# A retention kernel with folded expert weights: y's eviction and q's decay ahead of the scaling of k, and scores made directly ahead of their round's products

## The chip, the cores and the metric

The kernel runs on one core of one Trainium2 chip. The metric is the device time of one execution in microseconds (us). The kernel before takes 896.17 us (median of 3 runs, 893.97 to 897.81).

## The reference

q, k and v are 4 x 8 x 768 x 64 (batch, heads, tokens, head width), all fp32. For each head, with decay g = 1 - 2^(-5-h), a state of 64 x 64 is carried through the tokens: `state = g * state + outer(k[t], v[t])`, and `y[t] = scale * q[t] @ state`. The y of all heads, 3072 tokens x 512, goes through two layers without activation functions:

```
h   = ((x @ w1) * (x @ w2)) @ w3        # 512 -> 1024
x2  = h @ w_out                          # 1024 -> 512
out = maximum(x2 @ m1, x2 @ m2, x2 @ m3) @ m_out   # 512 -> 768 -> 512
```

## The kernel before

**Arithmetic.** Large products are made in three passes: an operand is split into a high part (ScalarE copies it to fp32r) and a low part (VectorE subtracts, `minus`, line 1020), and TensorE adds hi*hi, hi*lo and lo*hi (`three`, lines 579 to 582). The attention's own products are plain fp32 (each is two matmul records in the trace).

**Stages in order of time.** (1) *Fold*: w3 @ w_out is made in eight steps of K (`fold_step`), each of 24 matmuls of 128x512. For a step, ScalarE makes `fold_hi` (`fold_high`, line 795), VectorE makes `fold_lo` (`fold_low`, line 1051), in two buffers each; the result's eight banks are copied to `wf_stage` and stored by ScalarE's own queue (lines 815 to 820). Between the steps, both engines prepare the first four *pieces* of w1 and w2: a piece has 11 steps on VectorE (`piece_step`: 4 sums and 7 low parts) and 7 copies on ScalarE (`split_piece`). Before, iteration k of the fold (k = 2 to 5) holds all 11 steps of piece k-2. (2) *Attention*: 12 rounds, 6 chunks of 128 tokens for each of two pairs of batches. (3) *Up1*, the first layer's products by a seven-product scheme (`up_projection(up1)`, from line 727), then the folded matrix, up2 and the output. Stages from up1 on are bound by TensorE.

**A round i of attention.** `scores(i)` (line 601): k by q for two batches b, into banks 0 to 3, 16 products (32 records). VectorE multiplies them by the decay mask (`mask`, line 1069, 4 operations) into `probs`; GpSimd multiplies q by its decay in place, one operation for each b (line 571), once the scores that read the undecayed q are done. `attend(i)` (line 617): the state by the decayed q (line 634, called the inter products here; not in rounds 0 and 6), probs by v into y (line 649), and the new contribution to the state, dstate (line 665; not in rounds 5 and 11). dstate needs k by token (`kt_sb`, two buffers) scaled in place by its decay: GpSimd scales b = 0 in one operation (line 561), ScalarE b = 1 in eight (line 830), both named `decay_k`. VectorE then updates the state (`new_state`, line 1077), and ScalarE evicts y's two banks (`evict_y`, line 833). attend(i) may not begin before y of round i-1 is evicted (the wait at line 623 stands ahead of all its products). In rounds 6 to 11, ScalarE also issues two stores after each of the two evictions (line 847).

**The order, written out by hand.** TensorE: scores(0), then for each i scores(i+1), attend(i) (lines 671 to 675). ScalarE, for each i: decay_k of round i+1, some of pieces 4 and 5, evict_y(i) (lines 878 to 889). GpSimd: decay_k(0), then q's decay of round i, decay_k of round i+1 (lines 564 to 575). VectorE: mask(0), then mask(i+1), four piece steps, new_state(i). After the last rounds, ScalarE and VectorE make the items of up1's first batch: `difference` (line 1096), `split_item` and `low_item`, with evict_y(11) between split_item 2 and 3.

**Loads.** SP's queue (lines 382 to 429) loads in a fixed order. kt of round i+2 is issued after dstate(i); k, q and v are waited for in the same way. Piece 3 lies in the place of `kt_sb[1]`, and kt of round 1 waits until it is used up.

Of the kernel before, what the change touches and what calls it, by code (L numbers as in the profile page):

```python
# [18 lines left out]
CHUNKS = SEQ // P  # L19
# [5 lines left out]
ROUNDS = BATCH // 2 * CHUNKS  # L25
# [14 lines left out]
PRODUCTS = 7  # L40
# [93 lines left out]
def build(nc, qkv, tables, fold, w12, m, mo, out):  # L134
    ctx = ExitStack()
    with ctx:
# [33 lines left out]

        raw_at = [45056, 32768, 86016, 32768, 45056, 59392] + [66560, 70656] + [84992, 89088] * 4 + [84992]
        piece_raw = [tile(f"piece_raw{i}", R + a, [4, 2 * P]) for i, a in enumerate(raw_at)]
        sum_at = [[30720, 31744, 90112]] * 4 + [[63488, 64512, 65536]] * 2 + [[74752, 75776, 76800]] * 2 + [[93184, 94208, 95232]] * 9
        piece_sum = [[tile(f"piece_sum{i}_{j}", R + a, [2 * P]) for j, a in enumerate(sum_at[i])] for i in range(17)]
# [57 lines left out]
        scores_done, masked, y_done, x_evicted = sem("scores_done"), sem("masked"), sem("y_done"), sem("x_evicted")  # L234
# [6 lines left out]
        sums_made, piece_hi_done, piece_split = sem("sums_made"), sem("piece_hi_done"), sem("piece_split")  # L241
# [70 lines left out]
        PIECE_STEP = (3, 4, 5, 6, 8, 9, 10)  # L312
        STEPS = 11
# [2 lines left out]
        GRANULE_STEPS = 5  # L316

        ROUND_STEPS = 4

        def wait_granule(engine, g):  # L320

# [34 lines left out]
        def _(sp):  # L356
            def load_fold(k):
                if k == 0:
                    sp.dma_start(fold_raw[0][:, 0:HEAD], fold[0, :, 0:HEAD]).then_inc(head_loaded, 16)
                    sp.dma_start(fold_raw[0][:, HEAD:], fold[0, :, HEAD:]).then_inc(fold_loaded[0], 16)  # L360
                    return
                if k >= 3:
                    sp.wait_ge(fold_split, k - 3 + 2)
                sp.dma_start(fold_raw[k % 3][:, :], fold[k]).then_inc(fold_loaded[k % 3], 16)

            def load_w12(p):
                sp.dma_start(piece_raw[p][:, :, :], w12[p]).then_inc(piece_loaded[p], 16)

            def load_k(i):
                sp.dma_start(k_sb[i % 2][:, :, :], qkv[i, 1]).then_inc(k_loaded[i % 2], 16)  # L370

            def load_q(i):
                sp.dma_start(q_sb[i % 3][:, :, :], qkv[i, 0]).then_inc(q_loaded[i % 3], 16)

            def load_v(i):
                sp.dma_start(v_sb[i % 2][:, :, :], qkv[i, 2]).then_inc(v_loaded[i % 2], 16)

            def load_kt(turn):
                i = CHUNKS * (turn // 5) + turn % 5
                sp.dma_start(kt_sb[turn % 2][:, :, :], qkv[i, 3]).then_inc(kt_loaded[turn % 2], 16)  # L380
# [6 lines left out]
            load_fold(3)  # L387
            load_w12(2)
            load_fold(4)
            load_k(0)  # L390
            load_q(0)
            load_fold(5)

            sp.wait_ge(piece_split, PRODUCTS * 2)
            load_w12(3)
            load_w12(4)
            sp.dma_start(table[:, :], tables).then_inc(table_loaded, 16)
            load_k(1)
            load_q(1)
            load_fold(6)  # L400
            load_v(0)
            load_kt(0)
            load_fold(7)
            load_q(2)
            load_v(1)

            sp.wait_ge(piece_split, PRODUCTS * 4)
            load_kt(1)

            sp.wait_ge(fold_tile, K1)  # L410
            load_w12(5)
            sp.wait_ge(scores_done, 2)
            load_k(2)
            for i in range(ROUNDS):
                cb = i % CHUNKS
                turn = 5 * (i // CHUNKS) + cb
                if i + 3 < ROUNDS:
                    sp.wait_ge(scores_done, 2 * (i + 2))
                    load_k(i + 3)
                    if cb > 0:  # L420
                        sp.wait_ge(inter_done, turn)
                    load_q(i + 3)
                if i + 2 < ROUNDS:
                    sp.wait_ge(y_done, 2 * (i + 1))
                    if cb < CHUNKS - 1:
                        sp.wait_ge(dstate_done, turn + 1)
                    load_v(i + 2)
                    if cb < CHUNKS - 1 and turn + 2 < 10:
                        load_kt(turn + 2)
# [109 lines left out]
            for n in range(24):  # L539
                k = n // 3  # L540
# [14 lines left out]
        @block.gpsimd  # L555
        def _(pool):
            def decay_k(turn):
                pool.wait_ge(kt_loaded[turn % 2], 16 * (turn // 2 + 1))
                k = kt_sb[turn % 2][:, 0].rearrange("p (h d) -> p h d", h=HEADS)
                kdec = table[:, MASK_COLS + QDEC_COLS:MASK_COLS + QDEC_COLS + HEADS].unsqueeze(2)  # L560
                nc.gpsimd.tensor_tensor(k, k, kdec.to_broadcast([P, HEADS, DH]), ALU.mult)\
                    .then_inc(k_decayed0, 1)

            pool.wait_ge(table_loaded, 16)
            decay_k(0)
            for i in range(ROUNDS):
                cb = i % CHUNKS
                if cb > 0:
                    for b in range(2):
                        pool.wait_ge(scores_done, 2 * i + b + 1)  # L570
                        nc.gpsimd.tensor_tensor(q_sb[i % 3][:, b], q_sb[i % 3][:, b],  # L571
                                                table[:, MASK_COLS:MASK_COLS + QDEC_COLS], ALU.mult)\
                            .then_inc(q_decayed, 1)
                if i + 1 < ROUNDS and (i + 1) % CHUNKS < CHUNKS - 1:
                    decay_k(5 * ((i + 1) // CHUNKS) + (i + 1) % CHUNKS)

        @block.tensor
        def _(pe):
# [22 lines left out]
            def scores(i):  # L601
                pe.wait_ge(k_loaded[i % 2], 16 * (i // 2 + 1))
                pe.wait_ge(q_loaded[i % 3], 16 * (i // 3 + 1))
                for b in range(2):
                    if i == 0:
                        pe.wait_ge(wf_copied, 2 * b + 2)
                    else:
                        pe.wait_ge(masked, 4 * (i - 1) + 2 * b + 2)
                    for pair in range(PAIRS):
                        cols = slice(pair * P, (pair + 1) * P)  # L610
                        for odd in range(2):
                            rows = slice(odd * DH, (odd + 1) * DH)
                            mm = nc.tensor.matmul(bank[2 * b + odd][:, cols], k_sb[i % 2][rows, b, cols],
                                                  q_sb[i % 3][rows, b, cols], start=True, stop=True)
                    mm.then_inc(scores_done, 1)
# [52 lines left out]
                                                      start=True, stop=True)  # L668
                    mm.then_inc(dstate_done, 1)

            scores(0)
            for i in range(ROUNDS):
                if i + 1 < ROUNDS:
                    scores(i + 1)
                attend(i)

            def product(u, q, n):
# [104 lines left out]
        def _(act):  # L782
# [3 lines left out]
            def split_piece(p, k):  # L786

                n = PIECE_ORDER[k]
                act.wait_ge(piece_loaded[p], 16)
                if k >= 3:  # L790
                    act.wait_ge(sums_made, 4 * p + (1, 2, 3, 4)[k - 3])
                copy(piece_hi[p][:, n], piece_item(p, n).rearrange("p (j c) -> p j c", j=2))\
                    .then_inc(piece_hi_done, 1)
# [14 lines left out]
            fold_high(1)  # L808
            for k in range(2, K1):
                fold_high(k)  # L810
                if k < 6:
                    for n in range(PRODUCTS):
                        split_piece(k - 2, n)

            for i in range(K1):
                act.wait_ge(fold_tile, i + 1)
# [60 lines left out]

            decay_k(0)
            for i in range(ROUNDS - 1):
                if (i + 1) % CHUNKS < CHUNKS - 1:  # L880
                    decay_k(5 * ((i + 1) // CHUNKS) + (i + 1) % CHUNKS)
                for k in range(2 * PRODUCTS):
                    step = STEPS * (k // PRODUCTS) + PIECE_STEP[k % PRODUCTS]
                    if ROUND_STEPS * i <= step < ROUND_STEPS * (i + 1):
                        split_piece(4 + k // PRODUCTS, k % PRODUCTS)
                if i == CHUNKS:

                    act.wait_ge(piece_split, PRODUCTS * 6)
                evict_y(i)
            act.wait_ge(dstate_done, 10)  # L890
            split_item(up1, 0, 0)
            split_item(up1, 0, 1)
            split_item(up1, 0, 2)
# [124 lines left out]
        def _(dve):  # L1018
# [43 lines left out]
            fold_low(1)  # L1062
            for k in range(2, K1):
                fold_low(k)
                if k < 6:
                    for n in range(STEPS):
                        piece_step(k - 2, n)

            def mask(i):
                for b in range(2):  # L1070
# [113 lines left out]
            dve.wait_ge(table_loaded, 16)  # L1184

            dve.wait_ge(piece_split, PRODUCTS * 4)
            mask(0)
            for i in range(ROUNDS - 1):
                mask(i + 1)
                for step in range(2 * STEPS):  # L1190
                    if ROUND_STEPS * i <= step < ROUND_STEPS * (i + 1):
                        piece_step(4 + step // STEPS, step % STEPS)
                if i == ROUNDS - 2:
                    difference(up1, 0, 0)
                    difference(up1, 0, 1)
                new_state(i)
# [158 lines left out]
```

## Time and profile before

| what | value |
|---|---|
| median of 3 runs | 896.17 us |
| the profiled execution's own time | 890.74 us |
| its span | 888.9 us |
| PE busy | 849.9 us, 96% |
| DVE busy | 517.4 us, 58% |
| ACT busy | 260.5 us, 29% |
| POOL busy | 37.5 us, 4% |

The span is what the trace covers, and the profiled execution's time is 1.8 us more. PE is TensorE, DVE is VectorE, ACT is ScalarE, POOL is GpSimd and SP is SyncE; a q behind a name is the engine's queue of issues. Times are microseconds from the span's start. Busy PE is a sum of modelled durations that overlap, so that a row's length is a little more than its share of a dense stretch: starts are subtracted where lengths are wanted.

### The profile page before, as it was taken

To read this page: it belongs to the slowest core of one execution; us is meant where nothing else is said; L and a number is where in the kernel's file an instruction comes from. 1 tells how busy PE (TensorE), PEld (TensorE's weight loads), DVE (VectorE), ACT (ScalarE), POOL (GpSimd) and SP (SyncE) were. 2 spreads that over 40 slices of the span, in tenths; PEclk is the share of its full clock that TensorE was granted. 3 is DMA by queue.
4 is the path that set the end of the run, shared out by engine and by line. 5 is a ranking of instruction groups with operands and counts; after the bars stand their busy time and mean duration, and the time that the engine had idled before them with its cause. 6 is when DMAs were issued, how large, how long until landed. Compare 5 with 4: busy or idle time off the path is not lost.

```text
span 888.9 us, 13886 instructions
## 1 busy us (share of the span) xinstructions
PE 849.9 (96%) x5656; PEld 814.6 (92%) x5656; DVE 517.4 (58%) x929; ACT 260.5 (29%) x512; POOL 37.5 (4%) x34
## 2 busy tenths in 40 slices
PE   7887877999999999989999999999999999999998
PEld 6677776999999999989999999999999999988886
DVE  4746647687576584645666265685685685652220
ACT  4543525122131130314555330030030031223231
POOL 0013433000000000000000000000000000000000
PEclk9999989999999999999999999999999999999999
DMA  8757793213113022554666520021021021335531
GB/s 330 292 222 265 254 328 102 84 55 123 70 39 143 36 72 83 163 181 135 204 207 186 182 107 36 36 101 42 36 106 37 36 106 37 141 114 169 174 113 71
DMA packets 48510, 115.97 MB, mean 130 GB/s; under 512 B 3904, under 2 KB 28480, under 8 KB 46528
## 3 DMA queue, kind: packets, MB, share of 16 engines
q1 hardware_dynamic: 40768, 109.86, 34.9%
q10 hardware_dynamic: 7680, 5.24, 1.8%
q8 instruction: 44, 0.72, 0.3%
q14 instruction: 18, 0.15, 0.0%
HBM read 75.24 MB, written 39.85 MB: 129 GB/s over the span
## 4 chain that ended last, share of the span: by engine, by line
PE 87%; DVE 4%; DMA 3%; ACT 3%; issue 1%; ACTq 1%; POOL 1%; SPq 0%; DVEq 0%
PE bank L580 28%; PE bank L582 28%; PE bank L581 28%; DMA kt_sb<-qkv 3%; PE bank L649 2%; ACT fold_hi L784 1%; PE bank L634 1%; ACT kt_sb L830 1%; DVE w_lo L1020 1%; DVE xs_lo L1020 1%; ACTq L820 1%; POOL q_sb L571 1%; PE bank L665 1%; ACTq L847 1%; ACT x_out L784 1%
## 5 line engine op out<-in xcount | busy, mean ns | idle before, releaser
L580 PE MATMUL bank<-xs_hi,m_hi 128*128 128x384 f32 x504 | 168.8, 335 | 2.4 <-DVE v_temp L1132 2.4
L582 PE MATMUL bank<-xs_hi,m_lo 128*128 128x384 f32 x504 | 168.4, 334 | 0.0
L581 PE MATMUL bank<-xs_lo,m_hi 128*128 128x384 f32 x504 | 168.3, 334 | 0.0
L580 PE MATMUL bank<-xs_hi,w_hi 128*128 128x384 f32 x448 | 150.2, 335 | 3.5 <-DVE xs_lo L1020 2.8
L582 PE MATMUL bank<-xs_hi,w_lo 128*128 128x384 f32 x448 | 149.7, 334 | 0.0
L581 PE MATMUL bank<-xs_lo,w_hi 128*128 128x384 f32 x448 | 149.6, 334 | 0.0
L1132 DVE TENSOR_TENSOR temp<-temp,bank 128x384 f32<-128x384 f32 x152 | 83.5, 553 | 70.4 <-PE bank L582 70.3
L1132 DVE TENSOR_TENSOR h_set<-h_set,bank 128x384 f32<-128x384 f32 x140 | 77.5, 553 | 60.1 <-PE bank L582 59.1
L580 PEld LDWEIGHTS bank<-xs_hi,m_hi 128*128 128x128 f32 x504 | 94.6, 188 | 3.7 <-DVE v_temp L1132 3.7
L581 PEld LDWEIGHTS bank<-xs_lo,m_hi 128*128 128x128 f32 x504 | 94.6, 188 | 0.0
L582 PEld LDWEIGHTS bank<-xs_hi,m_lo 128*128 128x128 f32 x504 | 94.6, 188 | 0.0
L784 ACT ACTIVATE h_set<-bank 128x384 f32<-128x384 f32 x56 | 27.5, 491 | 212.4 <-PE bank L582 212.4
L580 PE MATMUL bank<-hh_hi,wf_hi 128*128 128x384 f32 x256 | 86.3, 337 | 2.8 <-DVE wf_lo L1020 2.8
L580 PEld LDWEIGHTS bank<-xs_hi,w_hi 128*128 128x128 f32 x448 | 84.1, 188 | 4.9 <-DVE xs_lo L1020 3.8
L582 PE MATMUL bank<-hh_hi,wf_lo 128*128 128x384 f32 x256 | 86.3, 337 | 0.0
L581 PE MATMUL bank<-hh_lo,wf_hi 128*128 128x384 f32 x256 | 86.1, 336 | 0.0
L581 PEld LDWEIGHTS bank<-xs_lo,w_hi 128*128 128x128 f32 x448 | 84.1, 188 | 0.0
L582 PEld LDWEIGHTS bank<-xs_hi,w_lo 128*128 128x128 f32 x448 | 84.1, 188 | 0.0
L1020 DVE TENSOR_TENSOR hh_lo<-h_raw,hh_hi 128x768 fp32r<-128x768 f32 x32 | 30.7, 958 | 57.6 <-ACT hh_hi L784 57.5
L1020 DVE TENSOR_TENSOR h_lo<-h_raw,h_hi 128x768 fp32r<-128x768 f32 x24 | 22.9, 958 | 63.1 <-ACT h_hi L784 63.1
L580 PE MATMUL bank<-mo_hi,h_hi 128*128 128x512 f32 x144 | 56.1, 389 | 0.0
L582 PE MATMUL bank<-mo_hi,h_lo 128*128 128x512 f32 x144 | 56.0, 389 | 0.0
(78 smaller groups left out, 1164.5 us busy)
## 6 DMA issues: line engine op xcount, KB each, us to landing
h_scratch<-h_set SPq DMA_DIRECT2D x56, 384.0 KB, 3.0
h_raw<-h_scratch SPq DMA_DIRECT2D x32, 384.0 KB, 3.7
h_raw<-h_scratch SPq DMA_DIRECT2D x8, 1152.0 KB, 6.2
k_sb<-qkv SPq DMA_DIRECT2D x12, 512.0 KB, 6.5
q_sb<-qkv SPq DMA_DIRECT2D x12, 512.0 KB, 6.7
v_sb<-qkv SPq DMA_DIRECT2D x12, 512.0 KB, 5.2
x_scratch<-x_out SPq DMA_DIRECT2D x8, 768.0 KB, 5.2
x_raw<-x_scratch SPq DMA_DIRECT2D x4, 1536.0 KB, 7.5
```

The source lines that it names most:

```text
L571: nc.gpsimd.tensor_tensor(q_sb[i % 3][:, b], q_sb[i % 3][:, b], table[:, MASK_COLS:MASK_COLS + QDEC_COLS], ALU.mult)\
L580: nc.tensor.matmul(dst, w_hi, v_hi, start=first, stop=False, skip_group_check=True)
L581: nc.tensor.matmul(dst, w_hi, v_lo, start=False, stop=False, skip_group_check=True)
L582: return nc.tensor.matmul(dst, w_lo, v_hi, start=False, stop=last, skip_group_check=True)
L634: mm = nc.tensor.matmul(bank[Y[odd]][g * DH:(g + 1) * DH, cols], state[rows, b, pair, :], q_sb[i % 3][rows, b, pair * P:(pair + 1) * P], s ...
L649: mm = nc.tensor.matmul(bank[Y[odd]][g * DH:(g + 1) * DH, cols], v_sb[i % 2][:, b, h * DH:(h + 1) * DH], probs[i % 2][:, b, odd, pair * P: ...
L665: mm = nc.tensor.matmul(bank[DSTATE][odd * DH:(odd + 1) * DH, cols], kt_sb[turn % 2][:, b, h * DH:(h + 1) * DH], v_sb[i % 2][:, b, h * DH: ...
L784: return nc.scalar.activation(dst, src, ACT.Copy)
L820: act.dma_start(wf_dram[:, i], wf_stage[i][:, :]).then_inc(wf_stored, 16)
L830: op = nc.scalar.activation(k, k, ACT.Copy, scale=kdec)
L1020: return nc.vector.tensor_tensor(dst, full, hi.bitcast(F32), ALU.subtract)
L1132: return nc.vector.tensor_tensor(dst, a, b, ALU.add)
```

## The change

In attention, TensorE makes scores(i) directly ahead of attend(i), and VectorE masks them in the same iteration; ScalarE evicts y of round i ahead of scaling k for round i+1; GpSimd decays q of round i ahead of scaling k for round i. Piece 3 is moved from the place of `kt_sb[1]` to that of `kt_sb[0]`, and the loads are issued in another order. In the fold, the 44 steps of pieces 0 to 3 are dealt out eight to an iteration (k = 2 to 7) in place of eleven (k = 2 to 5).

```diff
-        raw_at = [45056, 32768, 86016, 32768, 45056, 59392] + ...
+        raw_at = [45056, 32768, 86016, 4096, 45056, 59392] + ...
+        FOLD_STEPS = 8
 # SP
             load_fold(4)
+            load_w12(3)
             load_k(0)
             load_q(0)
             load_fold(5)
-            sp.wait_ge(piece_split, PRODUCTS * 2)
-            load_w12(3)
-            load_w12(4)
             sp.dma_start(table[:, :], tables).then_inc(table_loaded, 16)
             load_k(1)
             load_q(1)
             load_fold(6)
             load_v(0)
+            load_q(2)
+            load_fold(7)
+            sp.wait_ge(piece_split, PRODUCTS)
+            load_w12(4)
+            load_v(1)
+            sp.wait_ge(piece_split, PRODUCTS * 2)
+            load_kt(1)
+            sp.wait_ge(piece_split, PRODUCTS * 4)
             load_kt(0)
-            load_fold(7)
-            load_q(2)
-            load_v(1)
-            sp.wait_ge(piece_split, PRODUCTS * 4)
-            load_kt(1)
             sp.wait_ge(fold_tile, K1)
             load_w12(5)
-            sp.wait_ge(scores_done, 2)
-            load_k(2)
             for i in range(ROUNDS):
+                if i + 2 < ROUNDS:
+                    sp.wait_ge(scores_done, 2 * (i + 1))
+                    load_k(i + 2)
                 if i + 3 < ROUNDS:
-                    sp.wait_ge(scores_done, 2 * (i + 2))
-                    load_k(i + 3)
                     if cb > 0:
                         sp.wait_ge(inter_done, turn)
                     load_q(i + 3)
 # GpSimd: decay_k(0) ahead of the loop goes
-                if i + 1 < ROUNDS and (i + 1) % CHUNKS < CHUNKS - 1:
-                    decay_k(5 * ((i + 1) // CHUNKS) + (i + 1) % CHUNKS)
+                if cb < CHUNKS - 1:
+                    decay_k(5 * (i // CHUNKS) + cb)
 # TensorE
-            scores(0)
             for i in range(ROUNDS):
-                if i + 1 < ROUNDS:
-                    scores(i + 1)
+                scores(i)
                 attend(i)
 # ScalarE, fold
-                if k < 6:
-                    for n in range(PRODUCTS):
-                        split_piece(k - 2, n)
+                for n in range(4 * PRODUCTS):
+                    step = STEPS * (n // PRODUCTS) + PIECE_STEP[n % PRODUCTS]
+                    if FOLD_STEPS * (k - 2) <= step < FOLD_STEPS * (k - 1):
+                        split_piece(n // PRODUCTS, n % PRODUCTS)
 # ScalarE, rounds
-                if (i + 1) % CHUNKS < CHUNKS - 1:
-                    decay_k(5 * ((i + 1) // CHUNKS) + (i + 1) % CHUNKS)
...
                 evict_y(i)
+                if (i + 1) % CHUNKS < CHUNKS - 1:
+                    decay_k(5 * ((i + 1) // CHUNKS) + (i + 1) % CHUNKS)
             act.wait_ge(dstate_done, 10)
+            act.wait_ge(scores_done, 2 * ROUNDS)
 # VectorE, fold
-                if k < 6:
-                    for n in range(STEPS):
-                        piece_step(k - 2, n)
+                for step in range(FOLD_STEPS * (k - 2), min(FOLD_STEPS * (k - 1), 4 * STEPS)):
+                    piece_step(step // STEPS, step % STEPS)
 # VectorE, rounds
-            mask(0)
-            for i in range(ROUNDS - 1):
-                mask(i + 1)
+            for i in range(ROUNDS):
+                mask(i)
...
-                if i == ROUNDS - 2:
+                if i == ROUNDS - 1:
                     difference(up1, 0, 0)
                     difference(up1, 0, 1)
```

## Rows read from the trace of the kernel before

**Rows 1.** The page: the chain that ended last, share of the span by engine.

```profile
PE 87%; DVE 4%; DMA 3%; ACT 3%; issue 1%; ACTq 1%; POOL 1%; SPq 0%; DVEq 0%
```

**Rows 2.** The chain in order of time, attention: start us, us, what.

```profile
109.70 0.33 SPq L376
...
110.07 7.87 DMA kt_sb<-qkv
117.96 2.02 ACT kt_sb L830 x8
...
121.48 0.61 ACT x_out L784
```

**Rows 3.** TensorE's timeline, attention: start, us, engine, line, operation, [idle before <-releaser].

```profile
54.14 2.06 PE L613 MATMUL bank<-q_sb,k_sb 64*128 64x128 f32 x32
56.88 2.27 PE L613 MATMUL bank<-q_sb,k_sb 64*128 64x128 f32 x32 [0.69 <-DVE probs L1074]
...
62.91 1.15 PE L665 MATMUL bank<-v_sb,kt_sb 128*64 128x64 f32 x32 [1.87 <-ACT kt_sb L830]
64.00 2.06 PE L613 MATMUL bank<-q_sb,k_sb 64*128 64x128 f32 x32
...
82.64 2.06 PE L613 MATMUL bank<-q_sb,k_sb 64*128 64x128 f32 x32
84.63 1.10 PE L634 MATMUL bank<-q_sb,state 64*64 64x128 f32 x32
85.66 1.97 PE L649 MATMUL bank<-probs,v_sb 128*64 128x128 f32 x32
87.46 1.10 PE L665 MATMUL bank<-v_sb,kt_sb 128*64 128x64 f32 x32
88.49 2.06 PE L613 MATMUL bank<-q_sb,k_sb 64*128 64x128 f32 x32
94.57 1.98 PE L634 MATMUL bank<-q_sb,state 64*64 64x128 f32 x32 [4.03 <-POOL q_sb L571]
...
98.79 1.10 PE L665 MATMUL bank<-v_sb,kt_sb 128*64 128x64 f32 x32
...
138.49 1.10 PE L634 MATMUL bank<-q_sb,state 64*64 64x128 f32 x32 [1.70 <-ACT x_out L784]
```

**Rows 4.** The chain in order of time, fold: start us, us, what.

```profile
33.03 1.48 ACT fold_hi L784
...
39.72 1.48 ACT fold_hi L784
...
41.22 1.77 DVE fold_lo L1020
...
43.03 0.50 PE bank L580
```

**Rows 5.** TensorE's timeline, fold: the first matmuls of fold steps 1 and 2.

```profile
12.69 0.39 PE L580 MATMUL bank<-fold_hi 128*128 128x512 f32 x1
...
18.13 0.39 PE L580 MATMUL bank<-fold_hi 128*128 128x512 f32 x1
```

**Rows 6.** VectorE's timeline: piece steps of the fold, a round's masks, the first items of up1.

```profile
36.22 0.42 DVE L1028 TENSOR_TENSOR piece_sum<-piece_raw 128x256 f32<-128x256 f32 x1
...
39.22 1.09 DVE L1020 TENSOR_TENSOR w_lo<-piece_sum,w_hi 128x256 fp32r<-128x256 f32 x3
...
55.45 5.12 DVE L1074 TENSOR_TENSOR probs<-bank,table 128x512 f32<-128x512 f32 x8 [8.69 <-PE bank L613]
...
138.35 1.51 DVE L1109 TENSOR_TENSOR t_buf<-x 128x768 f32<-128x768 f32 x1
...
145.60 0.95 DVE L1115 TENSOR_TENSOR t_buf<-x 128x768 f32<-128x768 f32 x1
```

**Rows 7.** GpSimd's timeline: q's decay of round 1.

```profile
58.12 2.52 POOL L571 TENSOR_TENSOR q_sb<-q_sb,table 128x512 f32<-128x512 f32 x2 [9.58 <-PE bank L613]
```

**Rows 8.** Windows of 3 us, core 0: PE, PEld, DVE, ACT, POOL busy, PEclk, DMA share, GB/s.

```profile
78.00:81.00 3.00, 3.00 (x46) 2.67 (x43) 2.90 (x7) 1.10 (x5) 1.68 (x2) 0.58 0.20 52
...
93.00:96.00 3.00, 1.43 (x28) 1.46 (x32) 3.00 (x8) 0.00 (x0) 2.60 (x3) 0.69 0.42 172
...
108.00:111.00 3.00, 3.00 (x72) 2.93 (x69) 1.36 (x3) 1.11 (x3) 1.57 (x2) 1.00 0.98 309
114.00:117.00 3.00, 3.00 (x70) 2.93 (x68) 1.49 (x5) 0.00 (x0) 0.00 (x0) 1.00 1.04 404
```

More of the change, by code:

```diff
@@ L169, in build @@
         fold_lo = [tile(f"fold_lo{i}", R + 61440 + 6144 * i, [FOLD_COLS], F32R) for i in range(2)]
-        raw_at = [45056, 32768, 86016, 32768, 45056, 59392] + [66560, 70656] + [84992, 89088] * 4 + [84992]
+        raw_at = [45056, 32768, 86016, 4096, 45056, 59392] + [66560, 70656] + [84992, 89088] * 4 + [84992]
         piece_raw = [tile(f"piece_raw{i}", R + a, [4, 2 * P]) for i, a in enumerate(raw_at)]
@@ L564, in _ @@
             pool.wait_ge(table_loaded, 16)
-            decay_k(0)
             for i in range(ROUNDS):
```

## The prediction

> **What bounds the kernel now.** I read the page's chain first: 87% of the span ends on TensorE [rows 1], so outside attention and fold nothing that this change touches can pay. The chain in order of time then tells what holds TensorE in those two stages.
>
> In attention it is a loop over two rounds. Once dstate(i-1) is done SP issues v and kt of round i+1; kt lands 7.87 us after its issue; ScalarE scales it for 2.02 us; only then, by its program, does it evict y(i), with two stores issued between the two evictions [rows 2]; and attend(i+1) waits for that eviction. y(i) has long been ready. TensorE therefore idles 4.03 us ahead of the inter products at 94.57 (there behind GpSimd, whose q decay stands behind its own kt scaling), and 1.70 at 138.49 [rows 3]. A dense round is 88.49 - 82.64 = 5.85 us [rows 3]; from scores(0) at 54.14 to 145.60, where the third difference of up1 runs under y(11) [rows 6], a round takes some 7.6 us.
>
> In the fold the chain never touches TensorE's steady work: from one fold_hi to the next are 39.72 - 33.03 = 6.69 us, through fold_lo, eleven piece steps on VectorE and the last piece copy on ScalarE [rows 4], while TensorE's own 24 matmuls take 18.13 - 12.69 = 5.44 us [rows 5].
>
> **The fold.** Eleven piece steps take 39.22 + 1.09 - 36.22 = 4.09 us [rows 6], 0.37 each; eight take 3.0. With fold_lo's 1.77 [rows 4] VectorE needs 4.8 us an iteration. ScalarE's tie to it in one iteration is at worst fold_hi 1.48, fold_lo 1.77, three piece steps 1.1 and one copy 0.35: 4.7. Both are under 5.44, so TensorE becomes the bound and step 7 stays as it was, dense. Step 6 began at 43.03 [rows 4]; by TensorE alone it begins at 18.13 + 4 x 5.44 = 39.9. **-3.1 us.** The pieces now end about 45.4, not 40.3: kt of round 0 waits for the last, lands by some 51 even at 5 us, and is wanted only after the wf stores. Of the moved loads none is late: fold 6 and 7 wait only for fold_lo(3) and (4), and w12(3) moves ahead of k and q of round 0, wanted 35 us later. Priced at nothing; if cover fails, the late one is fold 6 or 7, a rival below.
>
> **Round 0.** dstate(0) ran at 62.91 behind ScalarE's wf stores and its scaling of k [rows 3]; that chain starts at the fold's end and moves with it, and round 0 ends at 64.00 - 3.1 = 60.9. scores(1) no longer fill the wait: y(0) begins at 51.0 + 3.3 (its third mask, below) and ends near 56.1, and dstate(0) begins at 62.91 - 3.1 = 59.8: TensorE idles some 3.7 us. Where it had idled 4.03 the granted clock was 0.69 over the 3 us of the restart, and 0.58 at another place [rows 8], so part of the time at 1.2 GHz, not 2.4; 98.79 - 94.57 = 4.22 us went into what takes 87.46 - 84.63 = 2.83 on the full clock [rows 3]. After 1.87 idle there was no such stretch: 62.91 to 64.00 is 1.09. The gap is nearest to 4.03, so I charge **+1.4**; ends 0 and 3.
>
> **An inner round.** The lookahead goes, and q's decay is now in series with it. Scores begin at 0. GpSimd starts 58.12 - 56.88 = 1.24 after them and needs 2.52 for both b, to 3.76 [rows 3, 7]. With a handoff of 0.05, inter b = 1 takes half of 1.03, then y 1.80 and dstate 1.03 (differences of starts from 84.63 to 88.49 [rows 3]): 3.76 + 0.05 + 0.52 + 1.80 + 1.03 = **7.16 us**. Beside it: masks start 55.45 - 54.14 = 1.31 in and take 0.64 each, so all four end at 3.87, and y wants the third at 3.23 [rows 6]; y(i-1)'s eviction ends within 1.5 us of the next scores, the stores between its halves included; the state is ready under the scores. In the series of twelve, rounds 1 to 4 and 7 to 10 are such; 5 and 11 have no dstate, 6.13; 6 has no inter products and waits for the third mask: 3.23 + 0.05 + 1.80 + 1.03 = 6.11.
>
> **kt's new path.** ScalarE now evicts first and scales behind it, GpSimd decays q first. What is queued behind kt is then only dstate(i) of the same round. kt of round i+2 is issued as round i ends and is wanted scaled 7.16 + 6.13 = 13.3 later; less 2.02 of scaling, 11.2 us for a landing that took 7.87 at its place in the chain [rows 2]. So this load leaves the chain. v has about as long, k and q longer. SP's new order of waits (scores(i), inter(i), dstate(i)) is the order in which TensorE ends them, so no load stands behind a later event.
>
> **The way into up1.** Round 11 begins at 60.9 + 8 x 7.16 + 6.13 + 6.11 = 130.4. The two first differences, once made under other waits, stand behind mask(11), and split_item 0 behind scores(11). Masks end at 130.4 + 3.9 = 134.3, two differences and one low part at 0.95 each [rows 6] end at 137.1, and the third difference begins at 137.2; it began at 145.60. **-8.4**, of which the fold is 3.1. Everything behind it (splits, eviction of y(11), item 3) keeps its distances.
>
> Here a port comes in. The first difference took 1.51 us while GpSimd was at work, the third 0.95 without [rows 6]. By the Trainium skill, SBUF — State Buffer, Who interferes with whom, a VectorE instruction with two SBUF inputs and a GpSimd one that reads SBUF lock each other out for a whole instruction; this trace agrees with 1.51 against 0.95. By that rule the differences might cost up to 1 us more if the decay of q for round 11 runs on under them; the sum has it ended by 134.2.
>
> **Sum.** Against the profiled execution: 890.74 - 8.4 + 1.4 = 883.7. The median of the runs is 5.4 above that execution, so the forecast for it is 896.17 - 7.0 = **889.2 us**. A measurement of this kernel can tell about 0.5%, 4.5 us, from no change: the bounds are 891.7 and 900.7.
>
> **Rivals.**
> *The loads become the bound.* A round moves four loads of 0.52 MB, and in rounds 6 to 11 stores of 0.52 beside them. The window with stores moved 309 GB/s at a DMA share of 0.98, the one without 404 at 1.04 [rows 8]. At 404 a round's loads need 5.2 us, no bound; at 309 a round with stores needs 8.5, 1.3 over 7.2. Loads are issued at the full rate beside stores in three rounds: +3.9, 893.1. Against it: kt has 11 us, and after round 8 the loads thin out. Chance 0.12.
>
> *The fold keeps its pace*, because a fold load or the interplay of pieces still holds it (the change then doesn't do what its re-dealing says): 3.1 less, 892.3. Against it stand the 4.8 us of VectorE. Chance 0.08.
>
> *TensorE's clock falls in every round* (the other side). Each inner round now has two gaps, 0.5 and 0.7 us, where a dense one had none. After 1.70 idle at 138.49 the next inter products still took 1.10 [rows 3], so single gaps of this size are harmless here; whether ten rounds at some 80% busy are, no row shows. A fall costs 1.4; beyond five of them the gain is gone, and one in each of the other eleven rounds gives 889.2 + 15.4 = 904.6. The Trainium skill, TensorE: Matmul & The Clock Gate, What's actually happening, says that the clock's gate is set by how busy TensorE has been lately and that half speed is the default, which speaks against this order. Chance 0.06.
>
> **How the numbers follow.** Forecast 0.74, loads 0.12, fold 0.08, clock 0.06. The forecast's own spread: the fall in round 0 may cost 0 or 3, the inner rounds are good to 0.1 each (0.8), and the runs themselves scatter by 2: 886 to 892. To hold the two nearer rivals the range reaches to 893.2, and down to 885.5. Faster by over 0.5% is the forecast, 0.74; within it fall the loads and the fold, 0.20; slower is the clock, 0.06.
>
> **What would show it.** Right: fold steps 5.44 us apart and scores(0) at 51.0; a single idle stretch of TensorE over 3 us, ahead of dstate(0); inner rounds 7.1 to 7.2 apart, their waits put down to GpSimd's q decay and never to kt; kt landed before ScalarE is through with y; the third difference near 137 to 139; everything after it shifted by one amount. Wrong: idle time ahead of dstate put down to kt (the loads), a granted clock under 1 in the middle of the rounds, or fold_hi still 6.7 apart. If the later stages don't keep the shift, something there absorbed it that I took to be dense.

## The result, and the profile after

The changed kernel takes 884.39 us (median of 4 runs, 880.6 to 885.83) against 895.11 for the kernel before (4 runs): a ratio of 0.9869, 95% interval 0.983 to 0.9909. Run again later (r2_after_again), it took 883.03 against 894.55 for the kernel before beside it, ratio 0.9884 (0.9866 to 0.9902). So it is faster by 1.2 to 1.3%, 10.7 to 11.5 us. The forecast was faster, by 7.0 us, to 889.2, with a range from 885.5: **the direction held, the size did not.** Yet the profiled execution of the changed kernel took 884.0 us (span 882.2), and the sum made against the profiled execution of before said 883.7.

The page's chain that ended last, changed kernel, to be read against [rows 1]:

```profile
PE 92%; DVE 2%; POOL 2%; ACT 1%; ACTq 1%; issue 1%; DMA 0%; SPq 0%; DVEq 0%
```

The transfers have gone from the chain (3% before), and GpSimd stands in it with 2%. TensorE's timeline of attention shows where (columns as in [rows 3]; lines L612, L633, L648 and L664 are the scores, inter products, y and dstate):

```profile
51.06 2.06 PE L612 MATMUL bank<-q_sb,k_sb 64*128 64x128 f32 x32
...
59.15 1.15 PE L664 MATMUL bank<-v_sb,kt_sb 128*64 128x64 f32 x32 [3.31 <-ACT kt_sb L828]
60.23 3.68 PE L612 MATMUL bank<-q_sb,k_sb 64*128 64x128 f32 x32
...
68.76 2.06 PE L612 MATMUL bank<-q_sb,k_sb 64*128 64x128 f32 x32
71.43 0.67 PE L633 MATMUL bank<-q_sb,state 64*64 64x128 f32 x16 [0.62 <-POOL q_sb L570]
72.58 0.67 PE L633 MATMUL bank<-q_sb,state 64*64 64x128 f32 x16 [0.47 <-POOL q_sb L570]
73.17 1.97 PE L648 MATMUL bank<-probs,v_sb 128*64 128x128 f32 x32
74.97 1.10 PE L664 MATMUL bank<-v_sb,kt_sb 128*64 128x64 f32 x32
76.00 2.06 PE L612 MATMUL bank<-q_sb,k_sb 64*128 64x128 f32 x32
```

scores(0) begin at 51.06 instead of 54.14; the one long idle stretch is that ahead of dstate(0), 3.31 us; every later inner round is 76.00 - 68.76 = 7.24 us, with the two short waits for GpSimd. In round 1 the scores took 3.68 instead of 2.06: the clock had fallen. The chain in order of time gives the loop (start us, us, what):

```profile
70.01 2.52 POOL q_sb L570 x2
...
72.58 0.67 PE bank L633 x16
73.24 1.90 PE bank L648 x32
75.14 0.93 PE bank L664 x32
76.07 1.12 PE bank L612 x16
```

ScalarE's timeline shows that kt has landed when ScalarE comes to it: no wait stands behind the row of its scaling, which in the kernel before came ahead of y's eviction [rows 2].

```profile
67.07 0.60 ACT L781 ACTIVATE x<-bank 128x512 f32<-128x512 f32 x1 [3.97 <-PE bank L648]
67.94 0.60 ACT L781 ACTIVATE x<-bank 128x512 f32<-128x512 f32 x1 [0.28 <-PE bank L648]
68.44 2.01 ACT L828 ACTIVATE kt_sb<-kt_sb,table 128x64 f32<-128x64 f32 x8
```

The windows of 3 us (columns as in [rows 8]) show the granted clock:

```profile
60.00:63.00 3.00, 3.00 (x37) 2.93 (x34) 1.42 (x3) 3.00 (x12) 0.69 (x1) 0.56 1.08 339
...
84.00:87.00 3.00, 1.96 (x40) 1.56 (x36) 3.00 (x7) 1.85 (x7) 2.50 (x3) 1.00 0.75 265
...
144.00:147.00 3.00, 1.85 (x7) 1.85 (x8) 2.86 (x4) 2.68 (x5) 0.00 (x0) 0.78 0.07 21
```

One fall after the wait ahead of dstate(0), none within the inner rounds though TensorE pauses twice in each, and one at the head of up1. The third difference, at 145.60 before [rows 6], began at 137.64; the rest of the span is 743.3 us before and 744.6 after, the 1.3 us more being that last fall. In all fourteen profiles of this document that rest is either 743.3 to 743.4 or 744.5 to 744.8: the fall is there or it isn't.

### The profile page after: what moved, and what is told of

Read it like the earlier page. It is cut to its first block, busy times and chain, and to the rows that moved or that the text cites. A ratio compares the mean times of both kernels' runs of the same rounds, so it can differ in the third digit from the quotient of the medians.

```text
span 882.2 us, 13887 instructions
## 1 busy us (share of the span) xinstructions
PE 849.2 (96%) x5656; PEld 812.7 (92%) x5656; DVE 517.2 (59%) x929; ACT 260.6 (30%) x512; POOL 36.3 (4%) x34
## 4 chain that ended last, share of the span: by engine, by line
PE 92%; DVE 2%; POOL 2%; ACT 1%; ACTq 1%; issue 1%; DMA 0%; SPq 0%; DVEq 0%
PE bank L579 29%; PE bank L581 29%; PE bank L580 29%; POOL q_sb L570 2%; PE bank L648 2%; PE bank L612 2%; PE bank L664 1%; DVE xs_lo L1019 1%; PE bank L633 1%; ACTq L818 1%; DVE probs L1072 0%; DMA fold_raw<-fold 0%; ACT kt_sb L828 0%; DVE v_temp L1130 0%; ACTq L845 0%
```

## The experiments

Times are medians; "attention" is the distance from scores(0) to the third difference of up1 in the run's own profiled execution. The kernel before took 894.0 to 895.1 beside them. r1 to r4 ran on one chip and r5 to r12 on another, and the kernel before itself differs by up to 1.1 us between these groups, so that a difference from r2 of that size can't be told.

| run | median us | scores(0) | attention us |
|---|---|---|---|
| before, first profile (890.74) | 895.11 | 54.14 | 91.5 |
| r1_before_again (893.34) | 893.36 | 56.13 | 90.8 |
| r12_before_third (894.19) | one run | 56.27 | 91.5 |
| changed, first profile (884.0) | 884.39 | 51.06 | 86.6 |
| r2_after_again (882.09) | 883.03 | 51.56 | 85.4 |
| r3_fold_eleven | 888.81 | 55.02 | 87.9 |
| r4_lookahead | 880.65 | 51.61 | 85.2 |
| r5_scale_k_first_scalar | 892.24 | 50.94 | 93.1 |
| r6_scale_k_first_gpsimd | 882.72 | 50.79 | 87.4 |
| r7_fill_round0 | 885.45 | 51.85 | 87.5 |
| r8_lookahead_early_k | **873.26** | 52.34 | **75.4** |
| r9_two_queues_only | 879.24 | 55.16 | 79.9 |
| r10_fill_ten | 882.50 | 51.83 | 85.0 |
| r11_q_decay_half | 877.15 | 51.60 | 79.2 |

**Where the missing 4 us are.** r1 and r12 are the kernel before, r2 the changed kernel, each without an edit.

> The kernel before, unchanged. Its profiled execution took 890.74 us, but four other runs took 893.97 to 897.81, and I had carried that distance over to the changed kernel, which did not show it. Theory 1: the distance lies in the rounds of attention, whose loop hangs on the landing of kt (seen between 4.8 and 11.1 us); the profiled execution was a lucky one. Then a fresh profile nearer to 895 shows the same fold (scores(0) at 54.1) and the same stages behind, and an attention stage, from scores(0) to the third difference of up1, some 4 us longer than the 91.5 us of rows 3 and 6. Rival A: the distance lies behind attention, in falls of TensorE's clock: then the third difference is near 145.6 again and the rest of the span is longer. Rival B: it is the chip or the day: then the fresh execution takes 890 to 891 again.

> The changed kernel, unchanged, on the same chip. All theories: 882 to 886 us. Theory 1 (nothing in its rounds hangs on a landing) wants rounds of 7.24 us again, equal to 0.1, and the runs' scatter to come from clock falls alone, such as the one seen at 144 to 150. Rival B wants the distance to the kernel before to be near 7 us, theory 1 and rival A 10 to 12.

> The kernel before once more, for a third profile. The second (893.34) was 2.6 us over the first (890.74): 1.4 in TensorE's start on the low clock, 0.6 in the fold, where fold_lo took 2.34 us beside GpSimd's scaling of k, 1.3 in a clock fall at the head of up1, less 0.7 in attention. Theory: the first execution was lucky in each of these independent things; a third shows at least one of them, or one more clock fall in attention, and 892 to 896. Rival: the first is typical for its chip and the time is 890 to 891.

Theory 1 fell: attention was 90.8 and 91.5 in the new profiles, not longer than 91.5. Rival B fell too: of 44 further executions of the kernel before (11 of r1, r12, and the references beside r1 and r5), none was under 890.77, and the medians were 893.4 to 895.1. The first profile was an execution at the edge, in several things at once. Its fold_hi(2) began at 12.96, where r1 had 14.34 and r12 14.48: TensorE's first matmuls of 128x512 take 0.63 us each and the later ones 0.39, and the change came at 9.0 there, at 11.8 and 11.9 in r1 and r12. That this is the clock's rise is read from these lengths alone, as the windows show a granted clock of 1.00 from the start. Its last but one fold_lo took 1.76 us; VectorE's timeline in r1, with GpSimd's beside it:

```profile
42.60 2.33 DVE L1020 TENSOR_TENSOR fold_lo<-fold_raw,fold_hi 128x1536 fp32r<-128x1536 f32 x1 [0.92 <-ACT fold_hi L784]
```

```profile
42.27 1.04 POOL L561 TENSOR_TENSOR kt_sb<-kt_sb,table 128x512 f32<-128x512 f32 x1 [41.83 <-DMA kt_sb<-qkv]
```

and GpSimd's in the first profile of the kernel before:

```profile
41.67 2.21 POOL L561 TENSOR_TENSOR kt_sb<-kt_sb,table 128x512 f32<-128x512 f32 x1 [41.23 <-DMA kt_sb<-qkv]
```

In the first profile fold_lo began at 41.22 [rows 4] and GpSimd, at 41.67, was the one held up (2.21 instead of 1.04), off the path; in r1 GpSimd began first and fold_lo, on the path, took 2.33. It took 2.35 in r12 and 2.64 in r9, which has the old loads as well. By the Trainium skill, SBUF — State Buffer, Who interferes with whom, the two lock each other out for a whole instruction and the order of issue decides who blocks; the trace agrees with both outcomes. In the changed kernel kt of round 0 lands later, GpSimd scales it at 48.52, and all fold_lo took 1.76.

Then the clock. The wait ahead of dstate(0) was 1.87 us in the first profile [rows 3], with no fall behind it; it was 2.02 in r1 and 2.04 in r12, and the scores behind it ran on the low clock. TensorE's timeline in r1:

```profile
65.06 1.15 PE L665 MATMUL bank<-v_sb,kt_sb 128*64 128x64 f32 x32 [2.02 <-ACT kt_sb L830]
66.14 3.63 PE L613 MATMUL bank<-q_sb,k_sb 64*128 64x128 f32 x32
```

Both also had the fall at the head of up1, 1.3 us. Summed over windows of 3 us, the shortfall (1 less the granted clock, times 3 us) was 8.5 us in the first profile of before, 10.3 in r1 and 12.0 in r12; 5.8 in the first of the changed kernel and 4.2 in r2. The mean granted clock of the kernel before was 0.985 to 0.990 in its executions, 0.990 in the first profile and in two of the other 44; the changed kernel's was 0.992 to 0.996. So rival A is part of it, with 1.3 us; up to scores(0) the start adds 1.4 to 1.5 and the blocked fold_lo 0.6; attention adds nothing, as r1 is 0.7 shorter there and r12 equal. From r12 to r2 the span falls by 892.4 - 880.3 = 12.1: 4.7 by scores(0), 6.1 in attention, 1.3 behind. r2 itself came as theory 1 and rival A wanted, 11.5 us from the kernel before and with rounds of 7.24.

**The fold alone.**

```diff
-        FOLD_STEPS = 8
+        FOLD_STEPS = 11
```

> The changed kernel with FOLD_STEPS = 11, the old dealing of the pieces in the fold; loads, orders and all else stay changed. Theory (the dealing alone makes the fold bound by TensorE): scores(0) at 54.1 instead of 51.1, time 3.1 us above the changed kernel, every inner round 7.24 as there. Rival (the earlier loads are what freed the fold): scores(0) stays near 51 and the time is the changed kernel's.

The theory's step showed: from fold_hi(2) to scores(0) are 41.2 us (13.81 to 55.02) against 37.9 in r2, 3.3 more, although the new loads stayed. The time is 5.8 above r2. The rest is mostly two waits that the changed kernel's profiles don't have, in round 8 (9.15 long) and round 9 (7.82). ScalarE's timeline in r3 shows the first, and the chain in order of time the second:

```profile
116.64 0.60 ACT L781 ACTIVATE x_out<-bank 128x512 f32<-128x512 f32 x1 [5.44 <-DMA x_scratch<-x_out]
```

```profile
106.21 15.21 DMA x_scratch<-x_out
...
121.50 0.61 ACT x_out L781
```

Both evictions wanted a buffer (there are three of `x_out`) whose store had not landed; the second of these stores, of 128 KB, took 15.21 us. Why it met this run and not the changed kernel, the runs don't say.

**ScalarE's queue, then GpSimd's.** Each put back alone in the changed kernel:

```diff
             for i in range(ROUNDS - 1):
+                if (i + 1) % CHUNKS < CHUNKS - 1:
+                    decay_k(5 * ((i + 1) // CHUNKS) + (i + 1) % CHUNKS)
...
                 evict_y(i)
-                if (i + 1) % CHUNKS < CHUNKS - 1:
-                    decay_k(5 * ((i + 1) // CHUNKS) + (i + 1) % CHUNKS)
```

> The changed kernel with only ScalarE's order put back: it scales k for round i+1 ahead of evicting y(i). GpSimd, TensorE, fold and loads stay changed. Theory K (y's eviction behind kt's landing was the loop): kt(i+1) is issued as round i-1 ends, lands 5 to 8 us later, is scaled in 2.0, then y(i) is evicted (1.2, with the stores 2.3), and the inter products of round i+1 want that 7.24 + 2.5 = 9.8 us after the issue. In rounds 1 to 4 that is 9.2 at a landing of 6, no wait; with stores 7.9 + 2.0 + 2.3 = 12.2, a wait of some 2.4 in four rounds, fewer if the loads are spread: +3 to +9 us over the changed kernel, waits before the inter products put down to ScalarE. Rival P (TensorE's new order alone pays, since it starts the inter products later): 0 to +1.

892.24, 9.2 over r2: nearly all that the change had gained. ScalarE's timeline in r5 shows the old loop, in the first half and in the rounds with stores:

```profile
66.54 2.02 ACT L828 ACTIVATE kt_sb<-kt_sb,table 128x64 f32<-128x64 f32 x8 [4.74 <-DMA kt_sb<-qkv]
68.46 0.71 ACT L781 ACTIVATE w_hi<-piece_raw 128x256 fp32r<-128x256 f32 x2
...
113.53 2.02 ACT L828 ACTIVATE kt_sb<-kt_sb,table 128x64 f32<-128x64 f32 x8 [7.57 <-DMA kt_sb<-qkv]
115.45 0.58 ACT L781 ACTIVATE x_out<-bank 128x512 f32<-128x512 f32 x1
```

ScalarE waits 4.74 and 7.57 us for kt, and its piece copies and y's eviction stand behind it. TensorE's timeline of r5 has the price: a round of 10.84 us from 68.24 to 79.08, and one of 10.59 with stores:

```profile
73.60 1.87 PE L633 MATMUL bank<-q_sb,state 64*64 64x128 f32 x32 [3.30 <-DVE state L1089]
...
117.75 1.66 PE L633 MATMUL bank<-q_sb,state 64*64 64x128 f32 x32 [3.06 <-ACT x_out L781]
```

The second waits for y's eviction itself. The first waits for the state, which VectorE updates behind a low part of a piece whose high part is ScalarE's copy, at 68.46; VectorE's timeline in r5:

```profile
68.89 0.76 DVE L1019 TENSOR_TENSOR w_lo<-piece_raw,w_hi 128x256 fp32r<-128x256 f32 x2 [4.15 <-ACT w_hi L781]
```

The clock fell at three places in attention. Theory K held in what it said of the loop, and the time is just above its +3 to +9. But it expected no wait in the first rounds, and the long one there came by this second path, from kt to a piece copy to the state. The largest wait of the kernel before came by it too, 5.23 us ahead of the inter products at 77.29. Its chain in order of time:

```profile
71.39 1.76 ACT kt_sb L830 x7
73.15 0.32 ACT w_hi L784
73.49 2.15 DVE w_lo L1020 x3
...
76.07 1.13 DVE state L1091 x4
77.29 1.98 PE bank L634 x32
```

The change cuts both paths with one move, since the scaling of k now stands behind the piece copies as well.

```diff
             pool.wait_ge(table_loaded, 16)
+            decay_k(0)
...
-                if cb < CHUNKS - 1:
-                    decay_k(5 * (i // CHUNKS) + cb)
+                if i + 1 < ROUNDS and (i + 1) % CHUNKS < CHUNKS - 1:
+                    decay_k(5 * ((i + 1) // CHUNKS) + (i + 1) % CHUNKS)
```

> The changed kernel with only GpSimd's order put back: it scales k for round i+1 ahead of decaying q for round i+1. Theory: q's decay of round i+1 is wanted 7.24 + 1.24 = 8.5 us after kt(i+1) is issued, and kt landing at 6 plus 1.04 is 7: no wait at 6, a wait of half a us or more where kt lands later than 7.4. So 0 to +3 us over the changed kernel, with longer waits for GpSimd in the rounds with stores alone. Rival (the queue of GpSimd was as much the bound as that of ScalarE, as the wait of 4.03 at 94.57 suggests): +5 or more.

882.72, no different from r2; two rounds of 7.43 and 7.77 us with stores are all that shows. With scores made late, GpSimd's order is worth nothing here.

**TensorE's order put back.**

```diff
+            scores(0)
             for i in range(ROUNDS):
-                scores(i)
+                if i + 1 < ROUNDS:
+                    scores(i + 1)
                 attend(i)
...
-            for i in range(ROUNDS):
-                mask(i)
+            mask(0)
+            for i in range(ROUNDS - 1):
+                mask(i + 1)
...
-                if i == ROUNDS - 1:
+                if i == ROUNDS - 2:
```

> The changed kernel with TensorE and VectorE in the old order again (scores(i+1), attend(i); mask(i+1)), while ScalarE still evicts y first, GpSimd still decays q first and the loads stay changed. Theory K (the loop through kt's landing and y's eviction was the bound, and ScalarE's and GpSimd's order alone breaks it; the new order of TensorE costs 1.3 us a round against the dense 5.85): rounds of 5.9 to 6.6, set by dense TensorE work or by the loads, some 5 to 10 us under the changed kernel. Rival S (the rounds then run into the loads: 2.1 MB a round, more with the stores): rounds near 7.2, the changed kernel's time within 1.5 us, with waits for kt ahead of dstate. Rival P (TensorE's order is what pays): back to about 892.

880.65, 2.4 under r2: rival P fell, and the time fits neither K (5 to 10 under) nor S (within 1.5). What held the rounds was neither kt nor the rate but k, as r4's timeline of TensorE says:

```profile
68.70 3.55 PE L612 MATMUL bank<-q_sb,k_sb 64*128 64x128 f32 x32 [2.57 <-DMA k_sb<-qkv]
```

k of round i+2 is issued, in SP's new order, behind the wait for dstate(i-1), one round ahead of scores that now come a round earlier. So k's loads were put back as well:

```diff
+            sp.wait_ge(scores_done, 2)
+            load_k(2)
             for i in range(ROUNDS):
-                if i + 2 < ROUNDS:
-                    sp.wait_ge(scores_done, 2 * (i + 1))
-                    load_k(i + 2)
                 if i + 3 < ROUNDS:
+                    sp.wait_ge(scores_done, 2 * (i + 2))
+                    load_k(i + 3)
```

> The kernel r4_lookahead with k's loads issued as before the change (k of round i+3 once scores(i+1) are done). r4_lookahead waited for k before its scores: 2.6, 1.1, 0.4, 1.9, 3.2 and 2.9 us. Theory (those waits are only the late issue): they go, rounds come down to 5.85 to 6.5 and the time to some 5 us under r4_lookahead, 875 to 878. Rival S (the loads are then the bound whatever the order: 2.1 MB a round, 2.6 with stores, at 380 and 309 GB/s are 5.5 and 8.5 us): the waits move to kt or v, mostly in the rounds with stores, and the time is within 2 us of r4_lookahead's.

**873.26 us, ratio 0.9764 (0.9745 to 0.9783) to the kernel before: the best version, 9.8 us under the changed kernel.** TensorE's timeline:

```profile
67.66 2.06 PE L613 MATMUL bank<-q_sb,k_sb 64*128 64x128 f32 x32
...
73.50 2.06 PE L613 MATMUL bank<-q_sb,k_sb 64*128 64x128 f32 x32
...
113.04 1.10 PE L634 MATMUL bank<-q_sb,state 64*64 64x128 f32 x32 [2.43 <-ACT x_out L784]
```

The theory held, and the time is even under its 875 to 878. Rounds of 5.84 us up to the stores, dense as the one at 82.64 in [rows 3]; what is left are mainly two waits, 1.49 and 2.43 us, behind `x_out` buffers whose stores had not landed; the second took 12.12 us to land.

**The two queues alone, in the kernel before.** The diffs of r5 and r6 the other way round, and nothing else.

> The kernel before with nothing changed but the two queues: ScalarE evicts y(i) ahead of scaling k for round i+1, and GpSimd decays q of round i ahead of scaling k of round i. TensorE's order (scores(i+1) ahead of attend(i)), VectorE's, the loads and the fold are those of before. Theory K: this alone takes the wait for kt out of the loop, and the run r8_lookahead_early_k (873.3) owes its attention stage to it: rounds of 5.85 us in the first half, 6 to 8 with stores, and the time is r8's plus the fold's 3 to 5: 876 to 879. Rival (the moved loads were needed as well, as kt of round 1 still waits for piece 3 here): a stall in rounds 1 to 3 and 882 or more.

879.24, ratio 0.9828 (0.9807 to 0.9849): 14.8 us under the kernel before beside it, 3.8 under the whole change as r2 measured it. The rounds of the first half are dense at 5.85, and the rival fell; one store took 14.99 us to land (103.67 to 118.66, where this run's median is 2.8) and cost a wait of 5.97. The profile of r8 is 7.4 us shorter: 2.8 up to scores(0), in the fold, and 4.5 in attention, where the stores' waits are. Which of the two queues gives how much in this order no run tells, as they were turned together.

**The fall in round 0.** Extra matmuls, of no use to the result, ahead of dstate(0): 24, then 10.

```diff
+                if i == 0:
+                    pe.wait_ge(wf_copied, 8)
+                    for n in range(24):
+                        nc.tensor.matmul(bank[7][:, 0:P], table[:, 0:P], table[:, 0:P], start=True, stop=True)
                 if cb < CHUNKS - 1:
```

> The changed kernel with 24 extra matmuls of 128x128 fp32, of no use to the result, into a free bank between y(0) and dstate(0), where TensorE idles 3.3 us. Theory C (that idle stretch makes TensorE's clock fall in some runs, and the kernel's scatter and part of its time are such falls): no granted clock under 1 at 57 to 66, dstate(0) no later than 59.8, the median 0.5 to 1.3 us under the changed kernel and the mean clock 0.996 in more of its runs. Rival: nothing changes, because the fall comes in a minority of runs (it was in one of two profiled executions of the changed kernel): within 0.5 us.

> The changed kernel with 10 extra matmuls of 128x128 fp32 in TensorE's wait ahead of dstate(0) instead of 24. The 24 of r7_fill_round0 ran 5.6 us and made dstate(0) 2.3 us late, which hid what they were to show; they did keep the clock. At 0.117 us a record, 10 (20 records) take 2.3 us and end ahead of dstate(0). Theory C: round 0 ends 9.3 us after scores(0), no granted clock under 1 before up1, mean clock 0.996 to 0.998 in every run, time 882 to 883.5 with less scatter. Rival: the fall comes all the same, because the fill is too thin, and time and clocks are the changed kernel's.

The 24 were sized wrong: 48 records took 5.62 us, dstate(0) came at 62.12, and the time rose to 885.45. The 10 left the place clean; r10's timeline:

```profile
56.54 2.50 PE L657 MATMUL bank<-table 128*128 128x128 f32 x20
59.64 1.15 PE L668 MATMUL bank<-v_sb,kt_sb 128*64 128x64 f32 x32 [0.61 <-ACT kt_sb L832]
60.73 2.06 PE L612 MATMUL bank<-q_sb,k_sb 64*128 64x128 f32 x32
```

In both, the clock stayed at 1.00 through attention, and mean clocks were 0.996 to 0.998. But 882.50 (881.29 to 884.31) can't be told from r2's 883.03: three of six profiled executions with that wait had no fall there anyway, and the scatter did not shrink, so falls at this place are not all of it.

**q's decay in series.** The second batch's decay is left out but for 8 of 512 columns.

```diff
+                        n = QDEC_COLS if b == 0 else 8
-                        nc.gpsimd.tensor_tensor(q_sb[i % 3][:, b], q_sb[i % 3][:, b],
+                        nc.gpsimd.tensor_tensor(q_sb[i % 3][:, b, 0:n], q_sb[i % 3][:, b, 0:n],
```

> The changed kernel with GpSimd decaying only 8 of 512 columns of q for the second batch of each pair: the decay of the rest is left out. Theory (the inner round's 7.16, measured 7.24, is scores to GpSimd 1.24, two decays 2.52, handoff, half the inter products, y and dstate): without the second decay TensorE waits for the masks instead, the third at 3.23 and the fourth at 3.87, and an inner round takes 6.0 to 6.2; eight rounds save about 9 us: 873 to 875. Rival (something else, such as the masks or the eviction, holds the round at nearly the same length): rounds stay above 6.8.

877.15, 5.9 under r2, and inner rounds of 6.54 us, neither the theory's 6.0 to 6.2 nor the rival's. r11's timeline says why:

```profile
66.79 2.06 PE L613 MATMUL bank<-q_sb,k_sb 64*128 64x128 f32 x32
69.46 1.10 PE L634 MATMUL bank<-q_sb,state 64*64 64x128 f32 x32 [0.62 <-POOL q_sb L571]
```

The first decay still holds the inner products to 2.67 us after the scores' start, and now both halves of them stand behind it: 2.67 + 1.04 + 1.80 + 1.03 = 6.54. The second decay's share of a round is therefore 0.70 us, and GpSimd holds the round with the first one too.

## Why the prediction was right and wrong

**The step that failed** is the last of the sum: "The median of the runs is 5.4 above that execution, so the forecast for it is 896.17 - 7.0". It took the distance between one profiled execution and the median for something that the change leaves alone. It was not: the two profiles of the changed kernel stood 0.4 and 0.9 under their medians. r1 and r12 showed that an ordinary execution of the kernel before has what its first profile lacked: a fold_lo blocked by GpSimd (0.6), a later rise at the start (1.4), a fall ahead of round 1 and one at the head of up1 (1.3). Its mean granted clock was 0.987 in most of the 44 and 0.990 in the first profile; the changed kernel's was 0.994 in four of eight executions, as in its first profile. 896.17 itself was high, a median of three: later medians of the kernel before are 893.4 to 895.1.

Against r1 and r12 the two profiles of the changed kernel are, in means, 10.7 us shorter, where 7.0 was forecast. scores(0) comes 4.9 sooner instead of 3.1; of the 1.8 between, 0.6 is the blocked fold_lo, which the change removes, and 1.0 the start. Attention is 5.1 shorter instead of 3.9, by the terms below. What is behind it is 0.7 shorter instead of nothing, by the fall at up1's head. The start and that fall come and go in profiles of either kernel, so that 1.7 of the missing 3.7 us may be chance of two profiles each. The waits of 3.4 to 5.2 us, behind which the clock fell in all three profiles of the kernel before, go with the change, but the first profile had them too, so that they are in its sum. That the range was laid only 3.7 us below the forecast is the same error: the scatter of 2 was put around a number some 5 too high.

**By terms.** The fold: -3.1 forecast, 54.14 to 51.06 measured, fold steps 5.44 apart; 3.3 of it is the dealing by r3. Not foreseen was that moving kt of round 0 takes GpSimd out of fold_lo's way. The inner round: 7.16 forecast, 7.24 measured in fifteen rounds of two profiles, and its parts account for r11's 6.54 as well. The fall in round 0: charged at 1.4, it cost 8.53 - 7.24 = 1.3 in the first profile and 0 in r2; of six profiled executions with that wait (the changed kernel twice, r3, r5, r6, r11) three had it, so that charging it in full was a coin's toss. Round 0 itself ended sooner than forecast, 60.23 instead of 60.9, as ScalarE issued its wf stores in 5.72 us instead of 6.40. Round 5 took 6.31, not 6.13, and round 6 took 5.54, not 6.11: y does not want the third mask at its start, as the sum had it; in rounds 0 and 6, which have no inter products, its first 8 of 32 records ran 1.1 us ahead of the rest. From scores(11) to the third difference it was 6.36, not 6.8, and the port's warning came to nothing: both first differences took 0.96. Together the third difference was forecast at 138.6 with the fall and came at 137.64, or 136.99 in r2. That the profiled 884.0 met the 883.7 is luck in part: the third difference was 1.0 sooner than the sum had it, and the fall at up1's head, which the sum didn't have, gave 1.3 back.

**The rivals.** Loads as the bound: kt, v and q never held the changed kernel; ScalarE waited 1.1 us for kt once. But the stores beside them bound three other runs (r3, r8, r9) through `x_out`, a place that none of the rivals named. The fold keeping its pace: no. The clock falling in every round: no, with gaps of 0.5 and 0.6 us in each. By the Trainium skill, TensorE: Matmul & The Clock Gate, What's actually happening, the default is the throttled state and activity releases it. The rival took from this that short pauses might cost the clock; behind the fall of round 0, the windows of the rounds show 1.00 throughout.

**What the forecast had and did not follow up.** It priced the new order of TensorE at 7.16 against 5.85 a round, and r8 confirms it: with the two queues turned and the lookahead kept, attention takes 75.4 instead of 85.4. The way from the kernel before to the changed one is, in medians: the two queues 14.8 us faster (r9), the fold and the moved loads another 6.0 (r8 against r9, some of it the one slow store), and the new TensorE order, with k's loads issued to suit it, 9.8 slower (r8 against r2). The TensorE order alone, with k's loads left late, was worth only 2.4 (r4).

## What to carry to other kernels

An in-order queue that puts a wait for a transfer ahead of work which is ready, and for which another engine waits, makes the transfer's landing part of the loop; putting two lines back in ScalarE's queue cost 9.2 us of 11.5 gained. Before a difference found in one profile is put on a median, profile the kernel before a second and third time: here the first was some 3 to 4 us better than the ordinary execution, in parts some of which the change touched. When a change mixes orders, cost each alone: two of its parts pulled in opposite directions.

## What the runs showed of the hardware that was not expected

- One and the same wait of TensorE is followed by the low clock in some executions and not in others. The wait at the head of up1, 2.0 to 2.3 us in thirteen of the fourteen profiles, was in seven of them, at 1.3 us each; the wait ahead of dstate(0), 2.8 to 3.5 us in six, was in three. In the kernel before, that wait was of 2.02 and 2.04 us with a fall (r1, r12) and of 1.87 without, but one of 2.15 in r1's round 10 had none either. The two pauses of 0.5 and 0.6 us in a round of 7.24 never had one.
- Stores of 128 KB, issued among loads of 512 KB, took up to 15.21, 14.99 and 12.12 us to land (r3, r9, r8), against medians of 3.5, 2.8 and 3.1 in the same runs. What held them is open.
- VectorE's fold_lo beside GpSimd's scaling of k: 1.76 us where it began first, 2.33 to 2.64 where it began second.
